# Routing logits summed inside the attention units instead of behind them

### What is the reference?

```python
def reference(q, k, v, tau, ...):                 # q, k, v: (4, 8, 576, 64)
    scores = (q @ k.T) / sqrt(64)                 # per batch and head
    thresh = scores.max(-1) - tau
    scores = where(scores >= thresh, scores, -1e9)
    attn = exp(scores - scores.max(-1));  attn = attn / (attn.sum(-1) + 1e-9)
    x = (attn @ v)                                # heads side by side: x is (2304, 512)

    xn = x / (norm(x) + 1e-6);  en = expert_emb / (norm(expert_emb) + 1e-6)   # 8 experts
    logits = xn @ en.T / moe_tau
    expert_idx = argmax(logits, axis=1)
    gate = softmax(logits)[expert_idx]
    y[mask_e] = gate * (relu(x[mask_e] @ w1[e]) @ w2[e])      # w1: 512x1024

    h = y @ w_in                                  # 512x2048
    return (h * tanh(softplus(h))) @ w_out
```

### Which lines change?

The embedding product is done for each head inside `turn_back`: beside the two transposes of a unit, two matmuls of 8 columns multiply `ot` by the 64 rows of the embedding that belong to the head. A lane's rows of `ot` sit in partitions 0 to 63 or 64 to 127, so a second copy of the embedding with its halves swapped (`embx`) is loaded. `norm` now writes 72 columns for each lane (64 of x and 8 of logits) into a ring `done` of three units. GpSimd copies the 64 columns to `x` and adds the 8 to `z` (`place`), three units behind. The transposes of x, the copies, the logit products and their back-transposes are gone, and the scale of the embedding is applied to `z` in one operation. The fetch of the first four gathers is moved ahead of one quarter of low weight parts on GpSimd.

```diff
+NSTAG = 3
+OW = DH + E
-    outs = ps[:, 0:2048].rearrange("p (t n) -> p t n", t=LANES)[:, :, 512 + S // 2:512 + S // 2 + DH]
+    outs = ps[:, 0:2048].rearrange("p (t n) -> p t n", t=LANES)[:, :, 512 + S // 2:512 + S // 2 + OW]
...
# sync
+            sp.wait_ge(x_placed, b * BODY)
# gpsimd
+        def place(u):
+            tile, head = place_of(u)
+            row = done[:, u % NSTAG, :, :]
+            g.wait_ge(normed, u + 1)
+            if u % BODY == BODY - 1:
+                g.tensor_copy(x[:, tile, head * DH:(head + HEADS) * DH].rearrange("p (t n) -> p t n", n=DH),
+                              row[:, :, 0:DH]).then_inc(x_placed, 1)
+                wait(g, z_added, u)
+                g.tensor_tensor(z[:, tile, :], z[:, tile, :], row[:, 0, DH:OW], ALU.add).then_inc(z_half, 1)
+                g.wait_ge(z_half, u // BODY + 2)
+                g.tensor_tensor(z[:, tile, :], z[:, tile, :], row[:, 1, DH:OW], ALU.add).then_inc(z_added, 1)
+            else:
+                tiles = slice(tile, tile + PAIRS + 2, PAIRS + 1)
+                g.tensor_copy(x[:, tiles, head * DH:(head + 1) * DH], row[:, :, 0:DH]).then_inc(x_placed, 1)
+                if u == 0:
+                    g.wait_ge(z_half, 1)
+                wait(g, z_added, u)
+                g.tensor_tensor(z[:, tiles, :], z[:, tiles, :], row[:, :, DH:OW], ALU.add).then_inc(z_added, 1)
...
                 row_sums(b, i)
+                if unit(b, i) >= 3:
+                    place(unit(b, i) - 3)
...
         for i in range(1, QUARTERS):
             load_quarter(1, 1, i)
+        for u in range(NUNIT - 3, NUNIT):
+            place(u)
         g.wait_ge(transposed, NUNIT)
         low_quarter(1, 1, 1, 1)
         g.wait_ge(pv_done, NUNIT)
-        low_quarter(1, 1, 1, 2)
...
-        for s in range(NEAR):
+        for s in range(FIRST):
+            gather(s)
+        low_quarter(1, 1, 1, 2)
+        for s in range(FIRST, NEAR):
             gather(s)
# scalar
-        route_copy(1)
         copy_ot(NITER - 1, ITER - 1)
-        for n in range(3, RG * KD, 2):
-            route_copy(n)
-        act.wait_ge(lg_mm, KD)
-        act.activation(lgt[:, :], ps[:, LG0:LG0 + RT * P], ACT.Copy).then_inc(lgt_act, 1)
+        act.wait_ge(x_placed, NUNIT)
+        act.dma_start(x_rows[:, NT - TPP:NT, D - P:D], x[:, NT - TPP:NT, D - P:D]).then_inc(x_stored, 16)
# tensor
-                t = pe.transpose(outs[:, lane, :], ot[rows, i % 2, :], ident[rows, lane * DH:lane * DH + DH])
-            t.then_inc(out_done, 1)
+                pe.transpose(outs[:, lane, 0:DH], ot[rows, i % 2, :], ident[rows, lane * DH:lane * DH + DH])
+            for lane in range(LANES):
+                rows = slice(lane * DH, lane * DH + DH)
+                head = place_of(u)[1] + (lane if tail(i) else 0)
+                m = pe.matmul(outs[:, lane, DH:OW], ot[rows, i % 2, :],
+                              (emb if head % 2 == lane else embx)[rows, head // 2, :], start=True, stop=True)
+            m.then_inc(out_done, 1)
...
-                elif i + 3 >= ITER:
-                    t_part(i + 3 - ITER)
...
-        pe.wait_ge(emb_scaled, 1)
-        for n in range(3, RG * KD):
-            t_part(n)
-            if n % RG == 1 and n > RG:
-                logits(n // RG - 1)
-        logits(KD - 1)
# vector, norm
+            wait(dve, x_placed, u - NSTAG + 1)
+            wait(dve, z_added, u - NSTAG + 1)
...
-                ins = dve.tensor_tensor(dst[:, 0:PAIRS + 2:PAIRS + 1, 0:DH], o[:, :, :],
-                                        orec[:, i % NREC, :].unsqueeze(2).to_broadcast([P, LANES, DH]), ALU.mult)
+                ins = dve.tensor_tensor(dst, o, orec[:, i % NREC, :].unsqueeze(2).to_broadcast([P, LANES, OW]), ALU.mult)
# vector, after the last unit
-        for n in range(4, RG * KD, 2):
-            route_copy(n)
-        dve.wait_ge(lg_mm, KD)
...
+        dve.wait_ge(z_added, NUNIT)
+        link(dve.tensor_tensor(z[:, :, :], z[:, :, :], er2[:, :].unsqueeze(1).to_broadcast([P, NT, E]), ALU.mult))
         link(dve.tensor_reduce(lmax[:, :], z[:, :, :], AX.X, ALU.max))
```

More of the change, by code:

```diff
@@ L53 @@
 KD = D // P
-RT = 4
-RG = (NT + RT - 1) // RT
 XW = D
-XRING = 2 * RG
 FIRST = 4
@@ L122, in build @@
     emb = sb("emb", [P, KD, E])
-    embn = sb("embn", [P, KD, E])
-    embsq = sb("embsq", [P, KD, E])
+    z = sb("z", [P, NT, E])
     ne = sb("ne", [P, E])
@@ L141, in build @@
     gslot = sb("gslot", [P, SLOTS])
+    at[0] = (at[0] + 512 - 1 - P) // 512 * 512 + P
     X0 = at[0]
-    x = sb("x", [P, NT + 1, XW])
-    at[0] += 32
+    x = sb("x", [P, NT, XW])
+    done = sb("done", [P, NSTAG, LANES, OW])
+    embx = sb("embx", [P, KD, E])
+    at[0] = X0 + (NT + 1) * XW * 4 + 32
     X1 = at[0]
@@ L162, in build @@
     tri = nc.alloc_sbuf_tensor_at("tri", [P, P], F32, offset=WB)
+    embsq = nc.alloc_sbuf_tensor_at("embsq", [P, KD, E], F32, offset=WB + P * 4)
     kh = [nc.alloc_sbuf_tensor_at(f"kh{a}", [P, S], F32R, offset=WB + HALF + a * S * 4) for a in range(2)]
@@ L178, in build @@
     assert mid[0] <= WB + 3 * HALF
-    WIDE = [n for n in range(XRING) if n % RG < RG - 1]
     sta = [WB + 3 * HALF - HALF // 4]
[L182 to L188, removed]
     lmax2 = sb("lmax2", [P, NT], F32, sta)
@@ L236, in build @@
     sta = [kept]
-    z = sb("z", [P, NT, E], F32, sta)
     incl = sb("incl", [P, E, NT], F32, sta)
     pref = sb("pref", [P, E, NT], F32, sta)
-    for n in range(XRING):
-        if n not in WIDE[0::2]:
-            xtr[n] = sb(f"xtr{n}", [P, (RT if n in WIDE else NT % RT) * P], F32, sta)
     xr = [X0]
@@ L324, in build @@
     rec_e = sem("rec_e")
-    emb_scaled = sem("emb_scaled")
+    embx_in = sem("embx_in")
+    x_placed = sem("x_placed")
+    z_half = sem("z_half")
+    z_added = sem("z_added")
     x_stored = sem("x_stored")
[L327 to L333, removed]
     sq_done = sem("sq_done")
@@ L425, in build, with place_of @@
     assert ITER % 2 == 0 and ITER % NREC == 0
-    def x_at(it, i):
+    def place_of(u):
+        it, i = u // ITER, u % ITER
         pair = it // (NITER // 2)
-        h, r = i // BODY, i % BODY
+        r = i % BODY
         row, head = (PAIRS, 0) if tail(i) else (r % PAIRS, r // PAIRS)
-        return it * (BUFS * DH) + pair * (TPP * XW - D) + (h * HEADS + head) * DH + row * XW
+        return pair * TPP + row, (it % (NITER // 2) * (ITER // BODY) + i // BODY) * HEADS + head
     q_rows = qT.rearrange("t l d q -> t (l d) q")
@@ L436, in build @@
     v_rows = v.rearrange("t l s d -> t (l s) d")
-    xf = x[:, :, :].rearrange("p t n -> p (t n)")
     def up_psum(f):
@@ L448, in ty_psum @@
         return ps[:, a:a + GW]
-    LG0 = 2048
-    Z0 = 3072
     INV0 = 3584
     GS0 = 3328
-    def chunk_ready(k):
-        return BODY * (H // HEADS + k + 1)
     def low_after(c):
@@ L474, in build @@
     assert low_after(EARLY - 1) < NUNIT
[L476 to L481, removed]
     def wait(eng, s, value):
@@ L598, in _ @@
         g.memset(ones[:, :], 1.0).then_inc(const_gp, 1)
+        g.memset(z[:, :, :], 0.0).then_inc(z_half, 1)
         g.wait_ge(const_gp, 3)
@@ L844, in _ @@
         act.dma_start(mtau[:, :], moe_tau).then_inc(emb_in, 16)
+        emb_halves = embT.rearrange("(k h p) e -> h p k e", h=2, p=DH)
+        act.dma_start(embx[DH:P, :, :], emb_halves[0]).then_inc(embx_in, 16)
+        act.dma_start(embx[0:DH, :, :], emb_halves[1]).then_inc(embx_in, 16)
         nc.scalar.preload_act_table_set("natural_log_exp_and_others")
@@ L1118, in weighted @@
             m.then_inc(pv_done, 1)
[L1120 to L1139, removed]
         def turn_back(body, i, last):
@@ L1175, in _ @@
         scores(0, 3)
+        pe.wait_ge(embx_in, 32)
         for b in range(NITER):
             attention(b, b == NITER - 1)
[L1180 to L1189, removed]
-        pe.wait_ge(emb_scaled, 1)
-        for n in range(3, RG * KD):
-            t_part(n)
-            if n % RG == 1 and n > RG:
-                logits(n // RG - 1)
-        logits(KD - 1)
[L1197 to L1203, removed]
         pe.wait_ge(hot, 1)
@@ L1436, in emb_scale @@
             link(dve.tensor_scalar(er2[:, :], er0[:, :], rtau[:, :], None, ALU.mult))
-            dve.tensor_tensor(embn[:, :, :], emb[:, :, :], er2[:, :].unsqueeze(1).to_broadcast([P, KD, E]),
-                              ALU.mult).then_inc(emb_scaled, 1)
         dve.wait_ge(const_gp, 7)
@@ L1451, in copy_max @@
                               accum_out=rmin[:, i % 2, t:t + 1]).then_inc(max_done, 1)
[L1453 to L1457, removed]
         def thresholds(body, i):
@@ L1482, in norm @@
             o = outs
[L1483 to L1486, removed]
+            dst = done[:, u % NSTAG, :, :]
             dve.wait_ge(out_done, u + 1)
             dve.wait_ge(norm_chain, u // DUO + 1)
+            wait(dve, x_placed, u - NSTAG + 1)
+            wait(dve, z_added, u - NSTAG + 1)
             if tail(i):
@@ L1492, in norm @@
                 for rows, to, t in parts:
```

(24 more changed lines are left out.)

### What does the profiler show before the change?

One profiled execution on the slowest core, in us unless ns is written; L12 is line 12 of the kernel. 1 busy time (PEld: TensorE's weight loads), 2 busy tenths in 40 slices (PEclk: granted clock), 3 DMA queues, 4 the chain that ended last, 5 costly groups with the idle time before them and its releaser, 6 DMA issues.

```text
span 1023.2 us, 22511 instructions
## 1 busy us (share of the span) xinstructions
PE 974.5 (95%) x7646; PEld 839.2 (82%) x7646; DVE 622.9 (61%) x1524; ACT 496.2 (48%) x876; POOL 549.9 (54%) x540
## 2 busy tenths in 40 slices
PE   7989999999859999999999999999999999999996
PEld 6777787777548888888888889999999999999995
DVE  7999999999562222222222247676666666666663
ACT  5878878887542222222222235555555555455452
POOL 2244344312557778876603557756556565565564
PEclk9999999999969999999999999999999999999998
DMA  8277564542748899988606563100100000000000
GB/s 215 83 220 214 160 177 120 147 124 90 240 115 258 244 364 356 340 269 291 200 22 224 178 205 125 53 1 32 32 11 22 31 31 31 0 31 0 11 21 31
DMA packets 101899, 136.04 MB, mean 133 GB/s; under 512 B 35569, under 2 KB 53233, under 8 KB 101297
## 3 DMA queue, kind: packets, MB, share of 16 engines
q1 hardware_dynamic: 73456, 66.55, 22.0%
q0 software_dynamic: 22336, 60.30, 19.1%
q10 hardware_dynamic: 6016, 7.96, 2.3%
HBM read 118.78 MB, written 16.00 MB: 132 GB/s over the span
## 4 chain that ended last, share of the span: by engine, by line
PE 90%; DVE 7%; issue 2%; ACT 1%; POOL 0%; DMA 0%; POOLq 0%; DVEq 0%; ACTq 0%
PE ps L1240 22%; PE ps L1242 22%; PE ps L1241 22%; PE ps L1116 6%; PE ps L1058 4%; PE ps L1085 4%; DVE pm L1469 4%; PE ps L1266 2%; PE ps L1067 1%; DVE sc L1449 1%; PE ps L1236 1%; PE ps L1108 1%; PE ps L1043 1%; PE ps L1315 1%; PE ps L1138 1%
## 5 line engine op out<-in xcount | busy, mean ns | idle before, releaser
L677 POOL TENSOR_TENSOR wl<-stage,wh 128x512 fp32r<-128x512 f32 x128 | 162.4, 1297 | 61.5 <-DVE pm L1469 32.5
L796 POOL TENSOR_TENSOR mg<-mw,mr 128x384 f32<-128x384 f32 x96 | 117.3, 1222 | 74.1 <-DVE mr L1696 73.8
L802 POOL TENSOR_TENSOR gl<-mg,gh 128x384 fp32r<-128x384 f32 x96 | 98.2, 1023 | 79.0 <-ACT gh L991 78.1
L1240 PE MATMUL ps<-yth,winh 128*128 128x384 f32 x384 | 130.9, 341 | 0.0
L1242 PE MATMUL ps<-yth,winl 128*128 128x384 f32 x384 | 129.5, 337 | 0.0
L1241 PE MATMUL ps<-ytl,winh 128*128 128x384 f32 x384 | 128.8, 335 | 0.0
L1469 DVE SCALAR_TENSOR_TENSOR pm<-sc,thr,ex 128x576 f32<-128x576 f32 x144 | 118.5, 825 | 0.5
L1241 PE MATMUL ps<-woutl,gh 128*128 128x512 f32 x288 | 113.5, 394 | 0.0
L1449 DVE TENSOR_SCALAR_CACHE_REDUCE sc<-ps,nscale 128x576 f32<-128x576 f32 x144 | 111.6, 812 | 2.4 <-PE ps L1149 1.4
L1240 PE MATMUL ps<-wouth,gh 128*128 128x512 f32 x288 | 113.0, 392 | 0.0
L1242 PE MATMUL ps<-wouth,gl 128*128 128x512 f32 x288 | 111.9, 389 | 0.0
(11 more groups left out here) (207 smaller groups left out, 2249.2 us busy)
## 6 DMA issues: line engine op xcount, KB each, us to landing
stage<-w SPq DMA_DIRECT2D x128, 256.0 KB, 5.6
wh<-w POOLq DMA_DIRECT2D x32, 1024.0 KB, 8.2
y_dense<-yo ACTq DMA_DIRECT2D x25, 256.5 KB, 5.1
vb<-v SPq DMA_DIRECT2D x48, 128.0 KB, 3.4
k_t<-kT SPq DMA_DIRECT2D x16, 288.0 KB, 4.6
q_t<-qT SPq DMA_DIRECT2D x15, 288.0 KB, 3.3
stage<-w_in SPq DMA_DIRECT2D x16, 256.0 KB, 3.4
winh<-w_in POOLq DMA_DIRECT2D x1, 4096.0 KB, 14.9
```

The costliest lines, as they stand in the source:

```text
L677: g.tensor_tensor(dst, raw, src.bitcast(F32), ALU.subtract).then_inc(w_split, 1)
L796: g.tensor_tensor(mg[:, f % 2, :], mw[:, f % 2, :], mr[:, f % 2, :], ALU.mult).then_inc(g_done, 1)
L802: g.tensor_tensor(gl[:, f % 4, :], mg[:, f % 2, :], gh[:, f % 4, :].bitcast(F32), ALU.subtract).then_inc(gl_ready, 1)
L1240: pe.matmul(out_, lhs_h, rhs_h, start=start, stop=False)
```

### What were the times without the change?

| | |
|---|---|
| median of 3 runs | 1024.99 us (1024.68 to 1025.6) |
| profiled execution | 1025.11 us, span 1023.2 us |
| PE busy | 974.5 us, 95% |
| DVE busy | 622.9 us, 61% |
| ACT busy | 496.2 us, 48% |
| POOL busy | 549.9 us, 54% |

### What did the forecast say?

The prediction took full VectorE in the attention and a serial 14.4 us stretch behind it as what matters. Its terms, 13 + 1 - 1 - 4 - 1 = 8 us gained, up to 12, were taken as 10: 1015 us, range 1009 to 1020.5.

### Faster or slower?

The edit cost 0.64% of the run time.

The changed kernel takes 1031.41 us (median of 4, 1030.84 to 1032.19), the kernel before it 1024.84 us in the same session: a ratio of 1.0064, 95% interval 1.0048 to 1.008. The change makes the kernel 0.6% slower. The profiled executions differ by 5.7 us (spans of 1023.2 and 1028.9 us).

The account below looks back on a forecast made before the run.

Parts of the forecast that it names:

- the stretch from the last norm to the first maximum of the logits: Behind the attention: 14.4 us of serial transposes, copies and logit products give way to about 1.4 us, giving back 13.0 us.
- The wait of TensorE for the low part of k: In the attention: GpSimd's placing delays k's low part, so scores come 0.3 to 0.6 us late in about nine of twelve split heads.
- contention of the two engines: GpSimd and VectorE getting in each other's way: may add 1 us or so.
- The strongest rival of the forecast: Attention: placing makes VectorE wait 0.2 us or more in all 72 units besides late scores; over 14 us, about 1029 us.
- the 4 us for the late low part of k: In the attention: late scores cost about 4 us, as VectorE has no idle time to catch up in.
- The two narrow products: On TensorE in each attention unit: about 0.1 us that mostly fits into its slack.
- The forecast's 1 us for two copies that fall away ahead of the last norm: On VectorE before the last norm: two copies of 1.29 us go, worth about 1 us more.
- The wider norm: In the attention: VectorE writes 144 instead of 128 columns in 72 units, costing about 1 us in all.
- should shift whole: Behind the logits: everything up to the first gather at 289.95 moves earlier whole; the experts behind keep TensorE busy without a gap.
- the forecast's sum of 8 us: Whole kernel: net gain 13 + 1 - 1 - 4 - 1 = 8 us, up to 12 if stalls are smaller; 10 taken.

### Why was the prediction wrong?

The forecast was 1015 us (1009 to 1020.5) and faster; the kernel took 1031.4 us, 6.6 us more than before.

The step that failed is the price of GpSimd and VectorE getting in each other's way: the forecast gave it 1 us, and it was 8.8 us.

What held: the stretch from the last norm to the first maximum of the logits shrank from 14.4 to 1.2 us, 13.3 us saved against 13.0 forecast. The wait of TensorE for the low part of k came as forecast too, 4.5 us in nine waits.

The main cause of the slower outcome is GpSimd's placing, which pushes its long splits under VectorE's masks. With the placing moved behind the splits, and nothing else touched, the changed kernel took 1024.0 instead of 1031.4 us. The forecast had "contention of the two engines" as a term, at 1 us. It was 8.8 us in the masks alone: a mask that took 0.81 us with GpSimd idle took 1.01 us when a split was still running as it started, and the mean over 144 masks rose from 825 to 886 ns. VectorE was full (99.5 of 100 us before), so every stretched mask delayed the end of the attention. Counted without overlaps, VectorE's time up to the end of its last mask adds up: it is 11.3 us longer, with 9.1 us more in the masks, 1.2 in the wider norms, 1.1 in the maxima (which the products delay, below) and 0.2 us more idle time, less 0.3 us in small operations. The strongest rival of the forecast, that VectorE would wait 0.2 us or more in every unit, gave 1029 us, and a slower kernel got a chance of 0.03. Its time came near, but not its mechanism: VectorE did not wait more, its masks got longer, and mostly in the units with a split. The kernel before already shows the price of a single mask: its last mask took 1.83 us (from 255.29), beside a split that was issued at 254.62, waited for the mask ahead of it and ended at 256.50.

The Trainium skill's page "SBUF — State Buffer", section "Who interferes with whom", says that a VectorE instruction with two SBUF inputs contends with a GpSimd instruction that reads SBUF, that the port pair which the two engines share is an exclusive lock, and that issue order decides who blocks. The traces agree for the mask, which has two SBUF inputs: it was longer by what was left of a split that had started first, less 0.17 to 0.19 us, and where a mask had started first, GpSimd's copy of 0.29 us took 0.82. The maximum, which reads PSUM, stayed at 809 to 813 ns in all runs, and two routing reductions, with one SBUF input, at 0.30 us. But two operations with one SBUF input and constants were held up as well: with one quarter of weight parts put back ahead of the gathers, they took 0.87 and 1.19 instead of 0.18 us.

The second step that failed was the 4 us for the late low part of k. The wait is real, but it was counted as if VectorE would stand idle for it. VectorE idled 7.6 us up to its last mask before and 7.8 us after. With the placing ahead only in units that split q or k, TensorE waited 4.6 us and the last norm came 3.5 us later than with all placing behind the splits, less than the 4.7 us by which the masks were stretched more. With the placing ahead only in the other units, TensorE hardly waited (0.6 us) and the last norm came 3.6 us later all the same.

The two narrow products, about 0.1 us in a unit that "mostly fits" into TensorE's slack, went into the sum as nothing. Put into the kernel before alone they moved the last norm by 2.4 us, and in 29 of 70 units the first maximum then waited for TensorE, instead of 9. The forecast's 1 us for two copies that fall away ahead of the last norm wasn't gained: from the last mask to the last norm it took 6.2 us before, 7.0 after, and 6.1 with the placing behind the splits. The wider norm went from 284 to 301 ns, 1.1 us over 64 units, as forecast. With the placing behind the splits the last norm is 4.1 us later than before; products (2.4), wider norm (1.1) and placing (0.7, measured as scratch work behind the splits of the kernel before) make up 4.2. The placing ahead instead of behind the splits is worth the other 8.0 of the 12.1 us.

The last wrong step was that everything behind the logits "should shift whole". The first routing maximum came 1.2 us earlier, and from there to the end 6.9 us were lost. The removed logits had hidden eight weight splits on GpSimd, 10 us of them. Now four of them run under the routing, where three operations of 0.31 us take 1.25, 1.26 and 0.92 us, and four stand behind the first gathers, so that the later gathers and the low parts of the next experts come later and TensorE waits 2.7 us for them. With these eight splits on VectorE, in its own gaps, and the gathers in one row again, the changed kernel took 1025.0 instead of 1031.4 us. With only one quarter put back ahead of the gathers TensorE's waits were gone and the routing paid 3.8 us instead. Another 0.9 us lies in the first slot, where the granted clock stays at 0.50 for longer (its mean is 0.70 from 302 to 304 us, against 0.92 from 300 to 302 us before); why wasn't separated in the changed kernel.

Once both costs are out of the way the gain is near the forecast's sum of 8 us: with the placing behind the splits and the eight splits on VectorE the kernel took 1017.3 us, a ratio of 0.9918 (0.9901 to 0.9934) to the kernel before. What moving the eight splits alone would give the kernel before wasn't run.

What stays open: why the two operations with one SBUF input were held up, and what made up the last 0.7 us of the 3.4 us lost between the first slot and the dense block, of which TensorE's two waits for low parts are 2.7.

### What carries over to other kernels?

An engine with idle time is not free room for new work: what counts is which of its operations is under way when the full engine starts one that cannot run beside it. In this kernel it paid to put the long work first in the gap and the short work last: 0.5 us of scratch work in each unit cost 8.4 us ahead of the splits and 1.6 us behind them. Look at the operations that read SBUF one by one in the timeline, not at their mean. And when a stage is removed, list what ran under it on the other engines: it lands in the next stage, and its deadline does not move.

### What did the runs show of the hardware?

- A VectorE operation can be held up by most of a GpSimd split: a 128x18 rounding (a constant added and subtracted) went from 0.18 to 1.19 us, a mask of 0.80 us up to 1.83 us in the kernel before and 2.00 us after. A mask that started with a split under way was longer by what was left of it, less 0.17 to 0.19 us, in all 35 cases of the changed kernel.
- VectorE makes the 128x512 split in 0.62 us (four in 2.49), GpSimd in 1.25 us undisturbed (four in 4.98).
- 22 unused products on TensorE brought the granted clock of the first slot from 0.50 to 1.00 and saved 2.8 us (1017.34 to 1014.52).
